# Attention values with V as the stationary operand, the mask inside the score products

### What is the reference?

```python
def _attn_ref(q, k, v):
    B, H, S, D = q.shape                      # 4, 8, 576, 64
    block = 64
    scores = 1.0 / np.sqrt(D) * np.matmul(q, k.transpose(0, 1, 3, 2))
    mask = (pos[:, None] // block) >= (pos[None, :] // block)
    scores = np.where(mask, scores, -1000000000.0)
    scores = scores - np.max(scores, axis=-1, keepdims=True)
    attn = np.exp(scores)
    attn = attn / (np.sum(attn, axis=-1, keepdims=True) + 1e-09)
    return np.matmul(attn, v)

# x: the heads side by side, [4, 576, 512]
# layer 1: u = x + real(fft(fft(x, axis=1), axis=2)); y = u + relu(norm(u) @ w_ch1) @ w_ch2
# layer 2: u = y + (y^T @ U @ V)^T;                   out = u + relu(u @ w_ch1) @ w_ch2
```

### What was edited?

- The value product is turned round: V of one head (64 columns) is the stationary operand, and the transposed probabilities of all later query rows, up to 320 columns, are the moving one. The two heads of a pair write the two halves of the partitions of one bank, alternating. The result has the features on the partitions; ScalarE copies it to SBUF, TensorE transposes it back in five products, and VectorE normalises a whole pair in two instructions.
- The mask is carried in 64 spare rows of the second score product, in place of a product of its own. Those rows are filled once; the high part of q is copied into the other 64 rows by a DMA for each head.
- The units of one head come in turn before those of the other, the two 64-row tiles share a unit (nine units to a pair), and the loop over pairs is unrolled.
- GpSimd scales all of q before VectorE splits it. The buffers of the probabilities lie where w2 was loaded early, so all of w2 is loaded after the last value product.

```diff
-                m = nc.tensor.matmul(dst[:, w - a - HD:w - a], mask_rows[:, :], mask_cols[:, :],
-                                     start=False, stop=True)
+                for i, (c, d) in enumerate(halves):
+                    for q, k in ((q_both, k_both), (q_mask, k_mask)):
+                        m = nc.tensor.matmul(psum[first + i][:, 0:d - c], q[:, s, h, a:a + P], k[:, s, h, c:d],
+                                             start=q is q_both, stop=q is q_mask)
...
+        SCORE_UNITS = ((4, 0), (3, 0), (2, 0), (1, 0), (0, 0), (4, 1), (3, 1), (2, 1), (1, 1))
+        SCORE_BANK = (0, 2, 3, 0, 1, 2, 0, 1, 2)
+        BANK_FREE = (-1, 0, 0, 1, 1, 3, 4, 5, 6)
...
-                m = nc.tensor.matmul(attn_ps[(k // 2) % 2][0:rows, P * h:P * h + P],
-                                     probT[0:kr, k % 2, key_tile, 0:rows],
-                                     v_sb[0:kr, s, key_tile, :],
-                                     start=key_tile == 0, stop=key_tile == t)
+            for j in range(NT):
+                for bank, (a, b) in enumerate(((0, SPLIT_COL), (SPLIT_COL, S))):
+                    q = max(a, P * j)
+                    if q >= b:
+                        continue
+                    for h in range(2):
+                        m = nc.tensor.matmul(out_ps[bank][HD * h:HD * h + HD, q - a:b - a],
+                                             v_sb[:, s, j, HD * h:HD * h + HD],
+                                             probT[:, h, PT_STEP * j + q:PT_STEP * j + b],
+                                             start=j == 0, stop=j == (2, 4)[bank])
...
+        def pe_out_rows(pe, p):
+            pe.wait_ge(out_evac, p + 1)
+            pe.wait_ge(evA, 4 * p + 5 if p < PAIRS - 1 else 4 * p + 4)
+            for t in range(1, NT):
+                m = nc.tensor.transpose(probT_ps[0][:, P * t - P:P * t], out_t[:, tile_start(t):tile_start(t) + P],
+                                        ident[:, :])
+            m.then_inc(ot_done, 1)
...
+        def dve_split_hi(dve, p, h):
+            s = p % 2
+            dve.wait_ge(load_qk[h], 64 * (p + 1))
+            if p > 1:
+                dve.wait_ge(s_done, UNITS * (p - 1))
+            nc.vector.tensor_copy(k_both[:, s, h, :], k_raw[:, h, :])
+            dve.wait_ge(scaled, 2 * p + h + 1)
+            nc.vector.tensor_copy(q_both[:, s, h, :], q_raw[:, h, :]).then_inc(qk_hi, 1)
...
+                for p in range(PAIRS):
+                    for h in range(2):
+                        copy_q(p, h)
+                        if p < PAIRS - 1:
+                            sp.wait_ge(split_done, 2 * p + h + 1)
+                            load_head(p + 1, h)
+                    if p > 1:
+                        sp.wait_ge(pv_done, p - 1)
+                        load_values(p, p % 2)
+                    load_w1(p)
+                    if p > PPB and p % PPB == 1:
+                        flatten(p // PPB - 1)
+                flatten(B - 1)
+                sp.wait_ge(pv_done, PAIRS)
+                for j in range(SLABS):
+                    load_w2(j)
                 sp.dma_start(model[:, :, :], model_tab).then_inc(small_tables, 16)
...
                 for p in range(PAIRS):
-                    split_pair(p)
+                    for h in range(2):
+                        scale_q(p, h)
+                        split_lo(p, h)
                     b, n = divmod(p - PPB - 1, PPB)
                     if b >= 0 and n < FOLD_PARTS:
-                        pool.wait_ge(qk_ready, 2 * (p + 1) + FREE1)
                         fold(b, n)
...
+                for p in range(PAIRS):
+                    more = p < PAIRS - 1
+                    pe_scores(pe, p, 2)
+                    if p:
+                        pe_values(pe, p - 1)
+                    pe_transposes(pe, p, 0, 0)
+                    pe_scores(pe, p, 3)
+                    pe_scores(pe, p, 4)
+                    pe_transposes(pe, p, 0, 1)
+                    pe_scores(pe, p, 5)
+                    if p:
+                        pe_out_rows(pe, p - 1)
+                    pe_transposes(pe, p, 0, 2)
+                    pe_scores(pe, p, 6)
+                    pe_transposes(pe, p, 0, 3)
+                    pe_scores(pe, p, 7)
+                    pe_transposes(pe, p, 1, 0)
+                    pe_scores(pe, p, 8)
+                    pe_transposes(pe, p, 1, 1)
+                    if more:
+                        pe_scores(pe, p + 1, 0)
+                    pe_transposes(pe, p, 1, 2)
+                    if more:
+                        pe_scores(pe, p + 1, 1)
+                    pe_transposes(pe, p, 1, 3)
```

More of the change, by code:

```diff
@@ L41 @@
 PPB = H // 2
-UNITS = 2 * NT
+UNITS = 9
 NF = B * S // P
@@ L49 @@
 CN = CT * P
-ORDER = (4, 0, 3, 1, 2)
 SCALE = HD ** -0.5
 MASKED = -1.0e9
+PT_STEP = S - P
+PT_COLS = 4 * PT_STEP + S
+PROB_COLS = sum(HD + P * t for t in range(NT))
+SPLIT_COL = HD + 2 * P
 def tile_rows(t):
@@ L60, in tile_start, with prob_start @@
     return 0 if t == 0 else HD + P * (t - 1)
+def prob_start(t):
+    return sum(HD + P * n for n in range(t))
 def transform_tables():
@@ L106, in build @@
         k_raw = sb("k_raw", [P, 2, S], stack=attention)
[L107 to L109 removed]
+        q_both = sb("q_both", [P, 2, 2, S], F32R, stack=attention)
+        q_mask = sb("q_mask", [P, 2, 2, S], F32R, stack=attention)
+        k_both = sb("k_both", [P, 2, 2, S], F32R, stack=attention)
+        k_mask = sb("k_mask", [P, 2, 2, S], F32R, stack=attention)
         v_sb = sb("v_sb", [P, 2, NT, P], stack=attention)
[L111 to L116, removed]
+        out_t = sb("out_t", [P, S], stack=attention)
+        neg_max = sb("neg_max", [P, 2, 2 * NT], stack=attention)
+        row_sum = sb("row_sum", [P, 2, 2 * NT], stack=attention)
+        guarded = sb("guarded", [P, 2, 2 * NT], stack=attention)
+        recip = sb("recip", [P, 2, 2 * NT], stack=attention)
         attention.close()
@@ L165, in build @@
         passed, x_cleared = sem("passed"), sem("x_cleared")
[L166 to L170, removed]
+        small_tables, mask_in, mask_done, scaled, qk_hi, k_split, split_done = map(
+            sem, ("small_tables", "mask_in", "mask_done", "scaled", "qk_hi", "k_split", "split_done"))
+        q_copied = [[sem(f"q_copied{s}{h}") for h in range(2)] for s in range(2)]
+        const_done, zeroed, s_done, max_done, exp_done = map(
+            sem, ("const_done", "zeroed", "s_done", "max_done", "exp_done"))
+        t_done, evA, evB, pv_done, out_evac, ot_done, norm_step, norm_done = map(
+            sem, ("t_done", "evA", "evB", "pv_done", "out_evac", "ot_done", "norm_step", "norm_done"))
         fold_step, y_done, ev_even, ev_odd, nyq_done = map(
@@ L219, in score_cols @@
+        SCORE_BANK = (0, 2, 3, 0, 1, 2, 0, 1, 2)
+        BANK_FREE = (-1, 0, 0, 1, 1, 3, 4, 5, 6)
+        def score_cols(n):
+            t, _ = SCORE_UNITS[n]
+            first = SCORE_BANK[n]
             if t == NT - 1:
-                first = k % 2 * 2
-                both = scores_ps[0:rows, 512 * first:512 * first + 1024]
+                both = scores_ps[:, 512 * first:512 * first + 1024]
                 return both.rearrange("p (a c) -> p a c", a=2)[:, :, 0:S // 2]
-            first = (k % UNITS - 2) % 4
@@ L224, in score_cols @@
[L224 to L241, removed]
-            if t == 0:
[L244 to L247, removed]
-            else:
-                first = k % 2 * 2 if t == NT - 1 else (k % UNITS - 2) % 4
+            if t == 0:
+                return scores_ps[0:HD, 512 * first:512 * first + 2 * HD].rearrange("p (h c) -> p h c", h=2)
@@ new lines, in score_cols, with pe_scores @@
+            return scores_ps[:, 512 * first:512 * first + width(t)]
+        def pe_scores(pe, p, n):
+            t, h = SCORE_UNITS[n]
+            s = p % 2
+            first = SCORE_BANK[n]
+            if t == NT - 1 or t == 0:
+                pe.wait_ge(split_done, 2 * p + (h if t else 1) + 1)
+                pe.wait_ge(q_copied[s][h if t else 1], 16 * (p // 2 + 1))
+            if t == NT - 1 and p < 2 and h == 0:
+                pe.wait_ge(mask_done, 2 * p + 2)
+            if UNITS * p + BANK_FREE[n] > 0:
+                pe.wait_ge(exp_done, UNITS * p + BANK_FREE[n])
+            if t == 0:
+                for g in range(2):
+                    for q, k in ((q_both, k_both), (q_mask, k_mask)):
+                        m = nc.tensor.matmul(psum[first][0:HD, HD * g:HD * g + HD], q[:, s, g, 0:HD].bitcast(F32),
+                                             k[:, s, g, 0:HD].bitcast(F32), start=q is q_both, stop=q is q_mask)
+            else:
+                a = tile_start(t)
+                w = width(t)
@@ L259, in pe_scores @@
-            m.then_inc(s_done, 1)
[L261 to L281, removed]
@@ L299, in evacuate @@
[L299 to L313, removed]
@@ L329, in act_exp @@
[L329 to L335, removed]
-                dst = dst.rearrange("p (a c) -> p a c", a=2)
```

(225 more changed lines are left out.)

188 lines of the change are left out of this document (60 added, 128 removed).

### What does the profiler show before the change?

The page is one execution under the profiler, slowest core; times in us unless marked ns, Lnnn a source line. Parts: engine busy times, 40 slices in busy tenths (PEclk is TensorE's granted clock), DMA queues, the critical chain, the costliest instruction groups (busy, mean ns, idle before and its releaser), DMA issues.

```text
span 1221.6 us, 19616 instructions
## 1 busy us (share of the span) xinstructions
PE 1206.6 (99%) x6612; PEld 1040.6 (85%) x6612; DVE 444.5 (36%) x1047; ACT 498.7 (41%) x1150; POOL 696.5 (57%) x629
## 2 busy tenths in 40 slices
PE   6999999999999999999999999999999999999998
PEld 5888888887768999999999999779998999999997
DVE  5777777774435223232323221233212112121211
ACT  3454445453114433443443443344344444444432
POOL 3337657472725666565666656435665665665664
PEclk9999999999999999999999999999999999999999
DMA  5336353631101000000000013200000000000000
GB/s 167 115 113 155 122 152 105 153 114 36 48 1 43 1 1 1 1 1 1 0 0 0 0 52 131 93 1 1 27 1 1 26 1 26 0 26 0 26 1 27
DMA packets 34637, 54.08 MB, mean 44 GB/s; under 512 B 3991, under 2 KB 13209, under 8 KB 34585
## 3 DMA queue, kind: packets, MB, share of 16 engines
q1 hardware_dynamic: 34296, 51.92, 14.3%
q10 hardware_dynamic: 288, 1.48, 0.3%
HBM read 43.95 MB, written 4.72 MB: 40 GB/s over the span
## 4 chain that ended last, share of the span: by engine, by line
PE 99%; SPq 0%; DMA 0%; DVE 0%; POOL 0%; issue 0%; POOLq 0%
PE scores_ps L405 33%; PE bank L419 33%; PE bank L293 13%; PE bank L278 5%; PE scores_ps L254 4%; PE scores_ps L1029 4%; PE bank L1048 2%; PE scores_ps L434 1%; PE scores_ps L246 1%; PE bank L543 1%; PE scores_ps L543 1%; PE bank L1051 1%; PE scores_ps L257 0%; PE bank L1017 0%; PE bank L529 0%; DMA k_raw<-kT 0%
## 5 line engine op out<-in xcount | busy, mean ns | idle before, releaser
L459 POOL TENSOR_TENSOR w_lo<-w_raw,w_hi 128x512 fp32r<-128x512 f32 x192 | 249.2, 1298 | 265.9 <-ACT w_hi L455 265.9
L490 DVE SCALAR_TENSOR_TENSOR h_lo<-scores_ps,h_hi 128x384 fp32r<-128x384 f32 x192 | 107.1, 558 | 545.3 <-ACT h_hi L486 545.3
L468 POOL TENSOR_TENSOR w_lo<-w_raw,w_hi 128x512 fp32r<-128x512 f32 x192 | 248.0, 1292 | 42.4 <-ACT w_hi L464 41.2
L405 PE MATMUL scores_ps<-inT_hi,w_hi 128*128 128x384 f32 x768 | 260.6, 339 | 0.0
L405 PE MATMUL scores_ps<-inT_hi,w_lo 128*128 128x384 f32 x768 | 258.7, 337 | 0.0
L405 PE MATMUL scores_ps<-inT_lo,w_hi 128*128 128x384 f32 x768 | 257.8, 336 | 0.0
L419 PE MATMUL bank<-w_hi,h_lo 128*128 128x512 f32 x576 | 227.8, 396 | 0.0
L419 PE MATMUL bank<-w_lo,h_hi 128*128 128x512 f32 x576 | 227.4, 395 | 0.0
L419 PE MATMUL bank<-w_hi,h_hi 128*128 128x512 f32 x576 | 224.9, 390 | 0.0
L486 ACT ACTIVATE h_hi<-scores_ps 128x384 fp32r<-128x384 f32 x192 | 94.5, 492 | 265.1 <-PE scores_ps L405 265.1
L464 ACT ACTIVATE w_hi<-w_raw 128x512 fp32r<-128x512 f32 x192 | 121.1, 631 | 155.4 <-PE bank L419 155.4
(11 more groups left out here) (96 smaller groups left out, 1212.5 us busy)
## 6 DMA issues: line engine op xcount, KB each, us to landing
q_raw<-qT SPq DMA_DIRECT2D x64, 144.0 KB, 2.8
k_raw<-kT SPq DMA_DIRECT2D x64, 144.0 KB, 2.9
v_sb<-v_tiles SPq DMA_DIRECT2D x16, 320.0 KB, 2.9
w_raw<-w1a SPq DMA_DIRECT2D x16, 256.0 KB, 3.1
w_raw<-w2a SPq DMA_DIRECT2D x16, 256.0 KB, 3.5
w_raw<-w1b SPq DMA_DIRECT2D x16, 256.0 KB, 2.7
w_raw<-w2b SPq DMA_DIRECT2D x16, 256.0 KB, 3.0
out<-x_flat SPq DMA_DIRECT2D x5, 768.0 KB, 3.5
```

Source lines behind the costliest of these rows:

```text
L405: m = nc.tensor.matmul(hid_ps[r][:, 0:CN], a[:, r, kd, :], b[:, parity, kd, :], start=kd == 0 and b is inT_hi and a is w1_hi, stop=kd == K ...
L459: nc.gpsimd.tensor_tensor(w1_lo[:, slab % 2, :, :], w1_raw[:, slab, :, :], w1_hi[:, slab % 2, :, :].bitcast(F32), ALU.subtract).then_inc(w ...
L468: nc.gpsimd.tensor_tensor(w2_lo[:, slab % 2, :], w2_raw[:, slab, :], w2_hi[:, slab % 2, :].bitcast(F32), ALU.subtract).then_inc(w2_lo_done, 1)
L490: nc.vector.scalar_tensor_tensor(h_lo[:, slab % 2, :], hid_ps[slab % 2][:, 0:CN], 0.0, h_hi[:, slab % 2, :].bitcast(F32), ALU.max, ALU.sub ...
```

### How long did it take before?

| what | before |
|---|---|
| time, median of 3 runs | 1222.63 us (1220.44 to 1222.79) |
| span of the profiled execution | 1221.6 us |
| TensorE matmul busy | 1206.6 us (99%) |
| VectorE busy | 444.5 us (36%) |
| ScalarE busy | 498.7 us (41%) |
| GpSimd busy | 696.5 us (57%) |
| chain that ended last | TensorE 99% |

### Faster or slower?

Change in run time: +0.79%.

| | before | after |
|---|---|---|
| time, median of 4 runs | 1222.70 us (1220.44 to 1222.79) | 1232.06 us (1229.93 to 1234.25) |
| ratio to before, 95% interval | | 1.0079 (1.0064 to 1.0093) |
| span of the profiled execution | 1221.6 us | 1228.1 us |

The account below looks back on a forecast made before the run. TensorE was taken to bound the attention stage. A 54 us gain, less 30 us for folds, some 8 us for small tables and 4 us for start and drain, left about 12 us: 1210 us, between 1174 and 1252.

Parts of the forecast that it names:

- Pace: Attention, per head pair: TensorE's own work falls to about 12.3 us, the pair to 14.3 us, gaining 54 us over 16.
- Two column halves at once: Attention's value products: array's two column halves likely work at once, taking 3.3 us per pair instead of 6.6 us.
- the strongest way to a slower kernel: Value products: the column halves don't overlap, adding 3.3 us to each of 16 pairs, giving 1260 us; slower 0.36 overall.
- the rate I named: Value products before the change: sixty records per pair, eight in about 1.2 us, so 8.8 us.
- The fold term: Attention: VectorE's split waits for GpSimd's scaling behind fold and moves; 9 to 11 us in three batches, 30 us in all.
- Small tables: Behind the second weight load: tables VectorE already waits 11.57 us for come later, costing some 8 us more.
- Start and drain: The kernel's start and drain: they add 4 us.

### Why was the prediction wrong?

The forecast was 1210 us, a gain of 12 us, and faster at 0.58; the kernel took 1232.06 us against 1222.70, 0.8% slower.

**The main cause.** The attention's steady pace did improve, from 17.68 to 13.75 us per pair, which is 59 us over 15 steps. But 55 us of it were lost again in the pairs in which a finished batch is moved and folded. There the next pair's q and k stand at the end of a chain on other engines: loads, the flattening moves (nine, five and nine in the three batches), the fold on GpSimd, the scaling on GpSimd, the split. In the first of these pairs VectorE stood 18.38 us before the scaling, TensorE stood still for 14.79 us, and the pair took 30.05 us. With two links of that chain loosened, so that VectorE scales for itself and the moves go out earlier, the kernel took 1185.34 us, ratio 0.9705 (0.9689 to 0.9721), against 1.0079 for the change as it is. That shows the cause: these two links cost 46 us of the time, and without them the change makes the kernel 3% faster.

**Pace (right).** I estimated TensorE's own work at 12.3 us per pair and the pace, with the waits between scores, maxima and exponentials, at 14.3 us, a gain of 54 us. It was 13.75 us, with TensorE busy for 11.5 us of it, which is a gain of 59 us.

**Two column halves at once (right, its size partly by luck).** I held it likely that the products of the two heads, which write the two halves of a bank, overlap, and named the contrary as the strongest way to a slower kernel. With the heads one after the other the value products took 5.23 us for a pair and not 2.94, and the kernel 1253.4 us, so they do overlap when alternated: 1.78 times as fast. The Trainium skill, in "TensorEngine Tiling (Array Packing)", sections Theoretical Speedup and Key Properties, says that tiles work independently and gives up to 2 times for two of them; these runs agree with it at 1.78 times, for float32 products of 64 columns. My 6.6 us one after the other, and 3.3 us at once, don't come out of the rate I named: at eight records of 128 columns in 1.2 us, 3,200 columns over two records take some 7.4 us, and half of that is 3.7. That 3.3 came that near to 2.94 is partly luck.

**The fold term (the step that failed).** For VectorE's split, which now waits for a scaling behind the moves and the fold, the prediction counted "9 to 11 us in each of three batches, 30 us in all". That this wait would come was right; it was sized too low: the traces show 55 us. The three pairs with the moves lost 16.3, 14.6 and 16.2 us beyond the pace, 47 us together, and the pairs behind them, with the other folds, some 9 us more; the last pair was 1.2 us below the pace. My 9 to 11 us are about what a fold (6.7 us) and the issue of five moves (the 4.20 us I had before me) come to. But in the first of the three pairs, from the end of the low parts before it (85.7 us) to VectorE's release (106.1 us) 20.4 us went by: 4.6 us of loads ahead of the moves, 6.1 us to issue nine of them, 2.2 us until they had landed, 6.7 us of fold, 0.7 us of scaling. Of VectorE's 18.4 us of waiting the pair lost 16.3 us. So the loads ahead of the moves were named and given no time, the landing was left out, and the moves were priced as five, though two of the three batches have nine, which the trace before shows at 6.15 us. The second and third folds of a batch were put at nothing: with VectorE scaling for itself the two pairs behind the first stall went from 15.80 and 14.55 us to 13.82 us each, so the scaling behind those folds is what they had lost by. With 55 us in place of 30 the sum of the prediction turns from 12 us faster to 13 us slower; 9.4 us slower was measured.

**VectorE's wait alone is not the cause.** The prediction put the loss at VectorE's new wait for the scaling. Taking only that wait away, with VectorE scaling for itself, gave 1215.34 us, 15 us and not the 55: the low part of q comes behind the fold too, and the next scores then waited 13.09 us for it. Starting only the moves earlier gave 1202.29 us, 28 us less. Together they gave 46 us, so each shortens the same chain.

**Small tables (right).** I gave 8 us to the tables that now stand behind the load of w2. The transform took 72.4 us and not 63.9. With the tables ahead of w2 it took 63.9 us again, and the kernel 1223.80 us, ratio 1.0026 (1.0015 to 1.0037).

**Start and drain (too low at the start).** I gave them 4 us. The first score product came at 17.4 us and not at 8.7, 8.8 us later, while the rest of the attention's ends became 6.5 us shorter, so that the net was 2.3 us. With the loads of the wave tables put back behind the first exponentials the scores began at 14.6 us, but hardly any of that reached the end of the attention (1229.01 us, not clearly less than 1232.06). What the start costs on its own remains open.

### What carries over to other kernels?

When the busiest engine gets less work, look at what the off-path engines do once in a while, not only in each round: here five or nine moves and a fold of 6.7 us behind them, in three of sixteen rounds, cost 47 us, because a step of every round was put behind them in GpSimd's order. A wait that shows at one engine need not be the link to mend; follow the chain to the transfer that starts it, and try whether removing the visible wait only moves the stall. Loads that a following stage needs first belong ahead of a bulk load on the same queue, however small they are.

### What did the runs show of the hardware that was not expected?

TensorE's clock fell and rose again within one stall. Before the change the granted clock was 1.00 in every stretch of the attention; in the stall after 91 us (columns: the stretch, its length, busy us of TensorE, its weight loads, VectorE, ScalarE and GpSimd, the granted clock, the DMA share and GB/s):

```profile
91.00:94.00 3.00, 1.78 (x17) 1.47 (x15) 0.00 (x0) 0.13 (x1) 0.00 (x0) 1.00 0.98 303
94.00:104.50 10.50, 0.00 (x0) 0.00 (x0) 0.00 (x0) 0.00 (x0) 5.52 (x5) 0.63 0.35 74
104.50:109.00 4.50, 0.59 (x2) 0.30 (x3) 2.84 (x7) 1.88 (x8) 3.67 (x5) 0.50 0.14 33
109.00:117.00 8.00, 7.27 (x37) 6.07 (x38) 5.42 (x13) 4.20 (x15) 5.39 (x6) 0.69 0.36 99
```

It falls while the engine is idle, is at the lower of its two levels (0.50 of full speed, 1.2 GHz) when work resumes, and is back at the upper one only during the next 8 us. From the transposes behind the normalisation to the next value products this pair takes 8.18 us (108.83 to 117.01), an undisturbed one 6.92 us (38.79 to 45.71). That is 1.3 us more, and 1.0 us in each of the two other stalls (181.56 to 189.51 and 256.38 to 264.32), small beside the stall itself. In the transform the same shows as 5.21 us for ten records that take 2.90 us elsewhere, at a granted clock of 0.54 from 320 to 326 us.

The clock in these rows does not show everything. In the kernel before, a score product of 448 columns took 0.72 us at 19.80 us and 0.45 us at 22.59 us, under a granted clock of 1.00 in both places; 0.72 us is also what it took in the stall, at 109.38 us of the kernel after. So the first products of the kernel before ran as slowly as those at the lower level, and its row did not tell.
